# Low parts of the weights on VectorE instead of GpSimd, with another placing of the attention work at the start and of the passes at the end

**Trace summary.** How to read it: one execution, slowest core, us unless ns; L and a number is a source line. 1 busy time by engine, 2 the same in 40 slices (tenths; PEclk the granted TensorE clock), 3 DMA queues, 4 the chain that set the end, 5 groups by cost and what they waited for, 6 DMA issues and landing times.

```text
span 1209.0 us, 15887 instructions
## 1 busy us (share of the span) xinstructions
PE 1188.1 (98%) x5266; PEld 978.5 (81%) x5266; DVE 1039.4 (86%) x1713; ACT 793.3 (66%) x1426; POOL 42.9 (4%) x43
## 2 busy tenths in 40 slices
PE   8989899999999999999999999999999999999998
PEld 6868688888888888878888888888888888888877
DVE  8999798898988989799898988979899898977765
ACT  5876566666666666666666666666666666667754
POOL 4432000000000000000000000000000000000000
PEclk9989999999999999999999999999999999999999
DMA  8320102011020101102011020110101010000001
GB/s 231 98 61 5 46 14 50 5 19 41 14 51 10 22 32 17 47 15 50 1 19 44 14 51 7 18 40 14 50 13 30 22 19 9 14 14 6 9 1 27
DMA packets 112422, 37.74 MB, mean 31 GB/s; under 512 B 101338, under 2 KB 107990, under 8 KB 112340
## 3 DMA queue, kind: packets, MB, share of 16 engines
q1 hardware_dynamic: 112196, 36.54, 12.8%
q10 hardware_dynamic: 144, 0.20, 0.0%
HBM read 24.89 MB, written 6.29 MB: 26 GB/s over the span
## 4 chain that ended last, share of the span: by engine, by line
PE 44%; DVE 38%; ACT 10%; issue 5%; SPq 2%; DMA 1%; ACTq 0%; DVEq 0%
PE hidden L442 21%; DVE act_lo L790 10%; DVE act_full L802 7%; DVE act_full L819 5%; PE sum_main L472 4%; PE sum_tail L473 4%; ACT act_hi L604 4%; PE sum_main L462 4%; PE sum_main L461 4%; PE sum_tail L470 4%; DVE mixed L724 3%; DVE product L719 3%; DVE curve L799 3%; SPq L353 2%; ACT curve L628 2%
## 5 line engine op out<-in xcount | busy, mean ns | idle before, releaser
L604 ACT ACTIVATE act_hi<-act_full 128x512 fp32r<-128x512 f32 x512 | 323.2, 632 | 347.0 <-DVE act_full L802 244.3
L790 DVE TENSOR_TENSOR act_lo<-act_full,act_hi 128x512 fp32r<-128x512 f32 x512 | 349.5, 687 | 116.5 <-ACT act_hi L604 113.0
L442 PE MATMUL hidden<-in_hi,up_hi 128*128 128x512 f32 x512 | 201.1, 393 | 7.6 <-DVE in_tail L759 6.1
L442 PE MATMUL hidden<-in_tail,up_tail_hi 128*128 128x512 f32 x512 | 200.0, 391 | 3.4 <-DVE in_tail L744 3.4
L472 PE MATMUL sum_main<-act_lo,down_hi 128*128 128x512 f32 x511 | 200.3, 392 | 2.4 <-DVE act_lo L790 1.8
L442 PE MATMUL hidden<-in_lo,up_hi 128*128 128x512 f32 x512 | 199.8, 390 | 1.5 <-DVE in_lo L741 1.5
L462 PE MATMUL sum_main<-act_hi,down_lo 128*128 128x512 f32 x512 | 199.7, 390 | 0.0
L442 PE MATMUL hidden<-in_tail,up_tail_lo 128*128 128x512 f32 x512 | 199.7, 390 | 0.0
L461 PE MATMUL sum_main<-act_hi,down_hi 128*128 128x512 f32 x512 | 199.7, 390 | 0.0
L442 PE MATMUL hidden<-in_hi,up_lo 128*128 128x512 f32 x512 | 199.6, 390 | 0.0
L473 PE MATMUL sum_tail<-act_lo,down_tail 128*128 128x512 f32 x512 | 199.5, 390 | 0.0
(11 more groups left out here) (93 smaller groups left out, 1068.3 us busy)
## 6 DMA issues: line engine op xcount, KB each, us to landing
x_win<-in_x SPq DMA_DIRECT2D x14, 960.0 KB
out<-raw_up SPq DMA_DIRECT2D x360, 16.0 KB, 1.5
in_lo<-result SPq DMA_DIRECT2D x224, 16.0 KB, 1.8
raw_down<-in_moe_w_out SPq DMA_DIRECT2D x8, 384.0 KB, 4.6
raw_up<-in_moe_w_in SPq DMA_DIRECT2D x8, 256.0 KB, 3.5
raw_up_tail<-in_moe_w_in SPq DMA_DIRECT2D x16, 128.0 KB, 4.2
logits<-in_weight_gen SPq DMA_DIRECT2D x16, 112.0 KB, 2.3
end_main<-result SPq DMA_DIRECT2D x112, 16.0 KB, 1.8
```

The source lines that it names most:

```text
L442: last = nc.tensor.matmul(bank[:, :], w[m][:, c * P:(c + 1) * P], v[m][b][:, :], start=k == 0, stop=k == 4)
L604: nc.scalar.activation(act_hi[q % 4][:, :], act_full[q % 2][:, :], ACT.Copy).then_inc(act_hi_ready, 1)
L790: nc.vector.tensor_tensor(act_lo[q % 4][:, :], act_full[q % 2][:, :], act_hi[q % 4][:, :].bitcast(FP32), ALU.subtract).then_inc(act_lo_rea ...
```

**Old kernel.**

- measured, median of 3: 1211.44 us (1210.7 to 1211.54)
- profiled execution: 1210.8 us, span 1209.0 us, mean granted clock 0.996
- PE busy: 1188.1 us, 98%
- DVE busy: 1039.4 us, 86%
- ACT busy: 793.3 us, 66%
- POOL busy: 42.9 us, 4%
- 70 to 90 us: 57 matmuls, PE busy 14.75, granted clock 0.83
- 90 to 110 us: 90 matmuls, PE busy 20.00, granted clock 1.00
- 130 to 150 us: 61 matmuls, PE busy 15.72, granted clock 0.91

**Task.**

```python
# attention: 2 x 4096 tokens, 192 wide, 8 heads, kernel of 7
w = softmax(weight_gen)                       # over the 7 taps
x = sum over k of w[b, s, h, k] * x_pad[b, s + k, h, :]     # causal, 8192 x 192
# first MLP, d_ff 2048
h = x @ w_in
g = where(h >= 1, h, where(h <= -1, 0, (h + 1)**2 / 4))
x = g @ w_out
# second MLP, d_ff 2048
h = x @ w_in2
out = (h - tanh(h)) @ w_out2
```

**Modification.** GpSimd no longer subtracts the weights' low parts; VectorE does, each part one slot after ScalarE has rounded it. The last four softmax steps of tile 1 move from ahead of the first chunk into it. Tile 2's softmax and mixing begin one half earlier and have their last steps at chunks 0 to 2 of the fifth half; its flip goes from chunk 4 to 2, its turn from chunks (4, 5) to (2, 3) of the sixth. In the very last chunk the two tail passes come first, and the output's halves change engines. An option that no half used, `clamp_on_act`, is gone.

```diff
         HALVES = [
-            Half(FIRST, Tile(0, 0), 0, 0, sums=SECOND, new_weights=True, attention=attend(TILE1, PRODUCTS, range(1, 8)),
+            Half(FIRST, Tile(0, 0), 0, 0, sums=SECOND, new_weights=True,
+                 attention=attend(TILE1, SOFTMAX[2:], (0, 0, 0, 0)) + attend(TILE1, PRODUCTS, range(1, 8)),
...
                  turn=TILE1, turn_at=(3, 4), turn_products=tuple(zip((0, 1, 2), PRODUCTS[4:])),
+                 attention=attend(TILE2, SOFTMAX, (2, 3, 6, 6, 7, 7), exp=5),
...
             Half(FIRST, TILE1, 0, 2 * HC, mid=Tile(0, 0), mid_sums=SECOND,
-                 attention=attend(TILE2, SOFTMAX, (0, 1, 3, 3, 4, 5), exp=2),
+                 attention=attend(TILE2, MIXING[0:2], (6, 7)),
                  splits=((0, 5, 0), (1, 5, 1), (3, 5, 2), (7, 5, 3))),
             Half(SECOND, Tile(0, 0), 0, 3 * HC, new_weights=True,
-                 attention=attend(TILE2, MIXING[0:8], range(8)),
+                 attention=attend(TILE2, MIXING[2:10], range(8)),
...
-            Half(FIRST, TILE1, 1, 4 * HC, flip=TILE2, flip_at=4,
-                 attention=attend(TILE2, MIXING[8:], (0, 1, 2, 3, 4)) + attend(TILE3, SOFTMAX, (5, 5, 7, 7, 7, 7), exp=6)),
-            Half(SECOND, Tile(0, 0), 1, 5 * HC, new_weights=True, mid=TILE1, turn=TILE2, turn_at=(4, 5),
+            Half(FIRST, TILE1, 1, 4 * HC, flip=TILE2, flip_at=2,
+                 attention=attend(TILE2, MIXING[10:], (0, 1, 2)) + attend(TILE3, SOFTMAX, (3, 4, 6, 6, 7, 7), exp=5)),
+            Half(SECOND, Tile(0, 0), 1, 5 * HC, new_weights=True, mid=TILE1, turn=TILE2, turn_at=(2, 3),
                  attention=attend(TILE3, MIXING[:2], (0, 1))),
...
-                    pool.wait_ge(weights_hi, piece * PARTS + part + 1)
-                    nc.gpsimd.tensor_tensor(lo, raw, hi.bitcast(FP32), ALU.subtract).then_inc(weights_lo, 1)
...
+                if n == 2 * CH * TILES - 1:
+
+                    nc.tensor.matmul(tail[:, :], down_tail[m][:, c, :], hi[:, :], start=False, stop=False)
+                    pe.wait_ge(act_lo_ready, n + 1)
+                    nc.tensor.matmul(tail[:, :], down_tail[m][:, c, :], lo[:, :], start=False,
+                                     stop=True).then_inc(last_tail_summed, 1)
...
+            fold_tails()
             for half in range(2):
                 turn_output(half)
...
+                for half in range(2):
+                    cols = slice(half * n * P, (half + 1) * n * P)
+                    nc.scalar.activation(end_main[:, cols], sum_main[FIRST][:, cols],
+                                         ACT.Copy).then_inc(last_main_ready, 1)
...
+                dve.wait_ge(weights_hi, piece * PARTS + part + 1)
+                done = weights_lo if c1 == PF else first_lo
+                nc.vector.tensor_tensor(lo, raw, hi.bitcast(FP32), ALU.subtract).then_inc(done, 1)
...
+                    late = [(slot - HC, *rest) for slot, *rest in before.splits] if before is not None else []
+                    for slot, piece, part in (*late, *ph.splits):
+                        if slot == q - 1:
+                            split_lo(piece, part)
...
             for part in range(2):
+                split_lo(0, part, c1=P)
+            for part in range(2):
                 input_lo(0, 0, part)
-            for step in range(2, SOFTMAX_STEPS):
-                attention_step(TILE1, step)
+            for part in range(2):
+                split_lo(0, part, c0=P)
+            for piece, part in SPLITS_NEXT:
+                split_lo(piece, part)
```

More of the change, by code:

```diff
@@ L161, in mixing_and_mlps @@
         flat_stored = sem("flat_stored")
-        last_main_summed = sem("last_main_summed")
+        last_tail_summed = sem("last_tail_summed")
         last_main_ready = sem("last_main_ready")
@@ L209, in __init__ @@
                          mid=None, end=None, splits=(), new_weights=False, sums=None, mid_sums=FIRST,
-                         turn_products=(), clamp_on_act=()):
+                         turn_products=()):
                 self.kind, self.s, self.parity, self.h, self.n0 = kind, tile.s, tile.parity, h, n0
@@ L216, in __init__ @@
                 self.sums = kind if sums is None else sums
-                self.mid_sums, self.clamp_on_act = mid_sums, clamp_on_act
+                self.mid_sums = mid_sums
         def tile_of(c):
@@ L460, in down @@
                 pe.wait_ge(act_hi_ready, n + 1)
+                if n == 2 * CH * TILES - 1:
[3 more added lines that the diff above has]
+                                     stop=True).then_inc(last_tail_summed, 1)
+                    nc.tensor.matmul(main[:, :], down_hi[m][:, c, :], hi[:, :], start=False, stop=False)
+                    nc.tensor.matmul(main[:, :], down_lo[m][:, c, :], hi[:, :], start=False, stop=False)
+                    nc.tensor.matmul(main[:, :], down_hi[m][:, c, :], lo[:, :], start=False,
+                                     stop=True).then_inc(down_done, 1)
+                    return
                 nc.tensor.matmul(main[:, :], down_hi[m][:, c, :], hi[:, :], start=first, stop=False)
                 nc.tensor.matmul(main[:, :], down_lo[m][:, c, :], hi[:, :], start=False, stop=False)
[L463 to L472, removed]
+                nc.tensor.matmul(tail[:, :], down_tail[m][:, c, :], hi[:, :], start=first, stop=False)
+                pe.wait_ge(act_lo_ready, n + 1)
+                nc.tensor.matmul(main[:, :], down_hi[m][:, c, :], lo[:, :], start=False, stop=final)
                 nc.tensor.matmul(tail[:, :], down_tail[m][:, c, :], lo[:, :], start=False,
@@ L489, in turn_product, with fold_tails @@
                     last.then_inc(product_turned, 1)
+            def fold_tails():
+                pe.wait_ge(fold_ready, 1)
+                pe.wait_ge(last_tail_ready, 1)
+                for j in range(J):
+                    bank, jj = hidden[j // (J // 2)], j % (J // 2)
+                    nc.tensor.matmul(bank[:, jj * D + P:(jj + 1) * D], tail_area[:, j * P:(j + 1) * P],
+                                     fold[:, :], start=True, stop=True)
             def turn_output(half):
-                bank = hidden[half]
+                pe.wait_ge(last_main_ready, half + 1)
                 for jj in range(J // 2):
                     j = half * (J // 2) + jj
[L496 to L502, removed]
+                    last = nc.tensor.transpose(hidden[half][:, jj * D:jj * D + P], end_main[:, j * P:(j + 1) * P],
+                                               identity[:, :])
                 last.then_inc(output_turned, 1)
@@ L531, in _ @@
                 down(before, q)
-            pe.wait_ge(fold_ready, 1)
-            pe.wait_ge(last_main_ready, 1)
+            fold_tails()
             for half in range(2):
@@ L590, in end_last @@
                 n = J // 2
[L591 to L595, removed]
+                act.wait_ge(down_done, 2 * CH * TILES)
+                for half in range(2):
+                    cols = slice(half * n * P, (half + 1) * n * P)
+                    nc.scalar.activation(end_main[:, cols], sum_main[FIRST][:, cols],
+                                         ACT.Copy).then_inc(last_main_ready, 1)
+                act.wait_ge(output_turned, 2)
+                nc.scalar.activation(result[:, n:J, :].rearrange("p j d -> p (j d)"), hidden[1][:, 0:n * D],
+                                     ACT.Copy).then_inc(result_ready[1], 1)
                 act.wait_ge(result_ready[1], 1)
@@ L612, in run @@
                     if ph.kind == FIRST:
-                        half = -0.5 if q in ph.clamp_on_act else 0.5
-                        nc.scalar.activation(c[:, :], h[:, :], ACT.Relu, bias=0.5, scale=half).then_inc(curve_ready, 1)
+                        nc.scalar.activation(c[:, :], h[:, :], ACT.Relu, bias=0.5, scale=0.5).then_inc(curve_ready, 1)
                     else:
@@ L622, in run @@
                     if ph.kind == FIRST:
-                        if q in ph.clamp_on_act:
-                            act.wait_ge(curve_ready, n + 1)
-                            nc.scalar.activation(c[:, :], c[:, :], ACT.Relu, bias=1.0, scale=-1.0).then_inc(clamp_ready, 1)
                         act.wait_ge(clamp_ready, ph.l0 + q + 1)
@@ L781, in end_last, with split_lo @@
                 n = J // 2
-                dve.wait_ge(down_done, 2 * CH * TILES)
+                dve.wait_ge(last_tail_summed, 1)
                 nc.vector.tensor_copy(tail_area[:, :], sum_tail[FIRST][:, :]).then_inc(last_tail_ready, 1)
-                dve.wait_ge(output_turned, 2)
-                nc.vector.tensor_copy(result[:, n:J, :].rearrange("p j d -> p (j d)"),
-                                      hidden[1][:, 0:n * D]).then_inc(result_ready[1], 1)
+                dve.wait_ge(output_turned, 1)
+                nc.vector.tensor_copy(result[:, 0:n, :].rearrange("p j d -> p (j d)"),
+                                      hidden[0][:, 0:n * D]).then_inc(result_ready[0], 1)
+            def split_lo(piece, part, c0=0, c1=PF):
```

(17 more changed lines are left out.)

**Outcome.** The edit hardly moved the run time (-0.39%).

The changed kernel took 1207.16 us (median of 7, 1206.13 to 1207.83) against 1211.44 before (7 runs, 1210.7 to 1213.0): a ratio of 0.9961, interval 0.9952 to 0.9971, so 4.3 us or 0.4% faster. The profiled execution took 1206.13 us, its span is 1204.3 us, 4.7 less than before.

The account below looks back on a forecast made before the run. The prediction took TensorE, busy 98% of the span, to bound the kernel, so that only its gaps count. 1211.4 - 4.5 (second gap) - 0.5 (first gap) - 0.8 (end) = 1205.6 us, range 1200.5 to 1210.0.

Parts of the forecast that it names:

- The second gap: TensorE at 136 to 141 us: waits of 1.5 and 2.8 us for tile 2's input go; 4.5 us won.
- The deduction from it: At the same place: the gap costs about 6.4 us, but a wait for act_full may stay, so 4.5 us counted.
- VectorE's load: VectorE up to 105 us: subtractions add some 17 us, clamp stretching of some 13 us goes; net a few microseconds more.
- The first gap: TensorE at 73 to 79 us, waiting 5.2 us for the second MLP's first input: 0.5 us won, within 2.5 either way.
- The end: After the last chunk: tail copy and folds leave the chain, half copies and result copies overlap; 0.8 us won.
- the two gap terms: TensorE's gaps at 136 to 141 us and 73 to 79 us: 4.5 and 0.5 us won.

**Why the prediction was right, and where it was not.**

The prediction said 1205.6 us, in 1200.5 to 1210.0, and faster with 0.79. The measured 1207.16 us lies inside; the gain was 4.3 us, not 5.8. The main cause is the wait near 136 us that went, with the low clock behind it: 6.0 us won there, of which 4.2 were left at the end, since VectorE's chain and not TensorE sets the pace later on. The parts below are counted in the two traces, which differ by 4.7 us; chunks are counted from 0 through the whole kernel.

- **The second gap goes, right.** It said that tile 2's input, turned two chunks earlier, comes before TensorE wants it, and that the gap of 1.5 and 2.8 us of waiting with the low clock behind it, near 136 to 141 us, goes. It went: 61 matmuls from 130 to 150 us before, 89 after, 6.0 us won there. With the turn alone put back two chunks, waits of 0.3 and 2.8 us came back, and the kernel took 1208.59 and 1210.08 us in two sets of ten executions. It kept 1.4 to 2.9 us of the gain (against 1211.44 before), so the turn is not all of it. Its first wait was 0.3 us where the old kernel's was 1.5; which of the other parts shortened it was not tried. The earlier mixing and flip are needed as well: with only the turn made earlier in the old kernel, ScalarE waited 2.46 us for the DMA of the blocks and the kernel took 1211.89 us, nothing won.
- **The deduction from it, near in size by luck.** The term was put at 4.5 us, less than the 6.4 that the gap costs, because TensorE might then wait for act_full in the same place. Such a wait came, but it took 0.47 us over four chunks and not 1.9, so 6.0 us were won. The rest of the deduction came from something that the prediction put at nothing: 1.75 us were lost again over the following bodies, so 4.2 of the gap were left. The cause: a body of 32 chunks takes TensorE 72.53 us and the chain through VectorE 72.97. The old gap had let VectorE catch up, and the old kernel ran at 72.53 to 72.63 for four bodies. With two vector additions of the mixing cut to a quarter of their width, so that part of the mixed rows lack two terms, both kernels ran at 72.53 to 72.56 us a body, the changed one took 1200.28 us and the old one 1207.49, and a lead of 7.19 us at chunk 64 was still 7.18 at the last chunk. The failed step is the first sentence of the prediction, that TensorE bounds the kernel and only its gaps count: that held only as long as VectorE still had the lead it had caught up, and the old kernel's own later bodies, 72.93 to 73.76 us, show that it had run out there as well.
- **VectorE's load, right.** It said that some 17 us of subtractions are nearly paid by clamps that no longer stretch, a few microseconds more in sum. VectorE's busy time rose from 1039.4 to 1042.4 us. The clamp's median up to 110 us is 427 ns after; with the subtractions put back on GpSimd it is 583 and its maximum 1144. The stretching was over-sized at 13 us: the clamps up to 110 us took 21.2 us before (28 of them) and 11.5 after (27), about 9.3 less for the same number. The Trainium skill, SBUF — State Buffer, Who interferes with whom, says that vector and GpSimd instructions of such kinds take a shared pair of ports by turns, whole instructions long; the clamp of 1.14 us beside a GpSimd subtraction and of 0.42 without one agrees.
- **The first gap, right, the size in part by luck.** Half a microsecond was said, within 2.5; chunk 48 starts 0.34 us earlier. Only 0.05 of that is the end of the wait (chunk 24); the other 0.29 is a shorter stretch at the low clock behind it. That stretch, chunk 24 to 28, took 10.75 us in the changed kernel, but 12.04 and 11.59 in two executions of the changed kernel with tile 2's turn put back, which changes nothing so early. Counted from chunk 0 to chunk 24, which leaves out when the first chunk starts, 0.43 us were won. The wait went from 5.2 to 4.7 us, since TensorE reached it later: a new wait of 1.14 us for up_tail_lo at 34 us, not foreseen, cost nothing more because TensorE had to wait at 74 us anyway. The move alone isn't resolved by the times: with the subtractions back on GpSimd the kernel took 1207.92 us, and its interval overlaps that of the whole change. In that kernel chunk 0 to 24 took 66.59 us, against 65.14 with the whole change and 65.57 before: the move won 1.45 us there and the new placing cost 1.0.
- **The end, over-sized.** 0.8 us was said, 0.12 measured. The last store is issued 9.24 us after the last chunk's start where it was 9.65, so 0.41 were won; the prediction took the folds to be off the chain, but eight fold matmuls (1.08 us) start only at 1199.51, after the tail copy, and hold the turns back to 1200.42, though the first half copy was made before. From the last issue to the end of the span it is 2.71 us after and 2.42 before, which takes back 0.29; why was not tried.

The miss of 1.5 us is thus about 0.7 us at the end, 0.4 in the two gap terms, and some 0.4 that the medians differ less than the profiled executions do.

**What to carry to other kernels.**

An engine that is 98% busy may still pace the kernel only where another chain has slack: compare the time of one steady period (here 72.97 us) with the bottleneck engine's own work in it (72.53). If they differ, a gap closed at the start is partly paid back, until the other chain is made lighter; two vector additions cut to a quarter of their width in each body were worth 6.9 us here (1207.16 to 1200.28), more than the whole change. That kernel leaves out part of the result, so it shows what lighter VectorE work would be worth and not how to get it. And an input can be asked for earlier only as far as the steps that make it, DMA among them, are earlier too.

**What the hardware did that was not expected.**

The same wait of TensorE was dear or cheap. In two executions of one kernel, the changed one with tile 2's turn put back two chunks, TensorE stood still for 0.3 and 2.8 us near 136 to 141 us; then came 13 matmuls of over 0.6 us, at the clock of 1.2 GHz, in one, and none in the other, and they took 1211.94 and 1207.11 us. Chunk 48 to 56 took 24.59 and 21.83 us, 2.8 of the 4.8 us between them; 1.1 were there at the start of chunk 0, 0.45 came behind the first gap, and 0.5 later on. Over both sets of ten, executions with a mean granted clock of 0.994 took 1209.8 to 1211.9 us, and those with 0.996 or 0.997 took 1207.1 to 1208.8.

The Trainium skill, TensorE: Matmul & The Clock Gate, What's actually happening, says that the number of matmuls at the low clock at a kernel's start differs from run to run of one kernel. These traces show the same behind a wait in mid-kernel, with 13 and none. A short gap is therefore to be judged by several executions.
